# Moving the attention product behind the second up block of a pair, except where a tile's last x is due

**Profiler page.** The page is one execution under the profiler, slowest core; times in us unless marked ns, Lnnn a source line. Parts: engine busy times, 40 slices in busy tenths (PEclk is TensorE's granted clock), DMA queues, the critical chain, the costliest instruction groups (busy, mean ns, idle before and its releaser), DMA issues.

```text
span 1162.5 us, 18743 instructions
## 1 busy us (share of the span) xinstructions
PE 1137.4 (98%) x5808; PEld 918.6 (79%) x5808; DVE 847.8 (73%) x1700; ACT 716.8 (62%) x1486; POOL 535.3 (46%) x561
## 2 busy tenths in 40 slices
PE   6999999999999999999999999999999999999998
PEld 4777888887788877778887877888888888888786
DVE  6676678888898888888878874467944579644766
ACT  6767777778887777777745543455624456344542
POOL 4778855555566566655544333550015520055300
PEclk9999999999999999999999999999999999999999
DMA  5554436555665556664443246768797777976667
GB/s 129 131 137 120 99 109 193 163 152 154 186 177 156 160 157 196 171 179 133 153 140 127 83 120 181 193 192 261 207 251 193 193 236 215 248 213 193 190 196 146
DMA packets 273484, 198.56 MB, mean 171 GB/s; under 512 B 158560, under 2 KB 197600, under 8 KB 273376
## 3 DMA queue, kind: packets, MB, share of 16 engines
q1 hardware_dynamic: 270688, 196.75, 60.3%
q10 hardware_dynamic: 2688, 0.52, 0.2%
HBM read 155.26 MB, written 41.94 MB: 170 GB/s over the span
## 4 chain that ended last, share of the span: by engine, by line
PE 85%; DVE 5%; ACT 4%; issue 3%; SPq 1%; DMA 1%; POOL 0%; DVEq 0%; ACTq 0%; POOLq 0%
PE psum L795 7%; PE psum L777 7%; PE psum L926 7%; PE psum L905 6%; PE psum L779 6%; PE psum L778 6%; PE psum L907 6%; PE psum L906 6%; PE psum L928 6%; PE psum L927 6%; PE psum L797 6%; PE psum L796 6%; PE psum L866 3%; PE psum L830 2%; PE psum L851 2%
## 5 line engine op out<-in xcount | busy, mean ns | idle before, releaser
L674 POOL TENSOR_SCALAR w_out_hi<-w_out_raw 128x512 fp32r<-128x512 f32 x96 | 71.0, 740 | 234.1 <-PE psum L797 229.4
L689 POOL TENSOR_SCALAR probs<-probs,row_inv 128x232 f32<-128x232 f32 (+1 forms) x192 | 147.3, 784 | 38.1 <-DVE row_inv L1370 38.1
L1178 ACT CAST part<-block 128x512 fp32r<-128x512 f32 x168 | 103.2, 621 | 96.6 <-PE psum L928 83.4
L1519 DVE TENSOR_TENSOR part<-block,part 128x512 fp32r<-128x512 f32 x168 | 125.7, 770 | 45.0 <-ACT part L1178 44.3
L795 PE MATMUL psum<-g_hi,w_out_hi 128*128 128x512 f32 x384 | 157.6, 410 | 0.4 <-DVE y_stage L1529 0.4
L747 POOL TENSOR_TENSOR block<-block 128x512 f32<-128x512 f32 x24 | 31.1, 1298 | 269.3 <-ACT block L1140 269.3
L777 PE MATMUL psum<-x_parts,w_in_hi 128*128 128x512 f32 x384 | 151.1, 394 | 3.3 <-ACT hs L1086 2.8
L797 PE MATMUL psum<-g_hi,w_out_lo 128*128 128x512 f32 x384 | 150.3, 391 | 0.0
L796 PE MATMUL psum<-g_lo,w_out_hi 128*128 128x512 f32 x384 | 149.8, 390 | 0.0
L779 PE MATMUL psum<-x_parts,w_in_lo 128*128 128x512 f32 x384 | 149.6, 390 | 0.0
L778 PE MATMUL psum<-x_parts,w_in_hi 128*128 128x512 f32 x384 | 149.6, 390 | 0.0
(11 more groups left out here) (110 smaller groups left out, 2432.0 us busy)
## 6 DMA issues: line engine op xcount, KB each, us to landing
part<-w_dram SPq DMA_DIRECT2D x336, 256.0 KB, 3.0
w_out_raw<-in_moe_w_out_dram SPq DMA_DIRECT2D x96, 256.0 KB, 2.9
w_dram<-y_stage SPq DMA_DIRECT2D x64, 256.0 KB, 2.4
vals<-in_v_dram SPq DMA_DIRECT2D x80, 112.0 KB
w_stage<-in_moe_w_in_dram SPq DMA_DIRECT2D x32, 256.0 KB, 3.3
w_dram<-slot SPq DMA_DIRECT2D x32, 256.0 KB, 3.0
y_dram<-y_stage SPq DMA_DIRECT2D x24, 256.0 KB, 3.7
block<-y_dram SPq DMA_DIRECT2D x24, 256.0 KB, 4.0
```

**Starting point.**

- median of 3 runs: 1163.3 us (1163.27 to 1163.5)
- profiled execution, its own time: 1164.35 us
- its span: 1162.5 us
- TensorE matmul busy: 1137.4 us (98%)
- TensorE weight load: 918.6 us (79%)
- VectorE: 847.8 us (73%)
- ScalarE: 716.8 us (62%)
- GpSimd: 535.3 us (46%)
- TensorE busy in 140 to 240, 240 to 340, 340 to 440 and 440 to 540 us: 100.00, 99.70, 99.90, 99.53 of 100 us
- TensorE busy in 60 to 140 us: 78.55 of 80 us
- TensorE busy in 540 to 640 and 640 to 740 us: 98.61, 97.90 of 100 us
- granted TensorE clock: 0.999

**Reference program.**

```python
def reference(...):                      # B, H, S, D = 4, 8, 768, 64; 3072 tokens
    scores = q @ k.T / sqrt(D) + bias    # ALiBi-like slope bias
    scores = where(is_global | is_local, scores, -1e9)   # 8 global keys, 96 local ones
    a = softmax(scores)
    x = (a @ v)                          # -> (3072, 512)
    h = x @ w_in                         # 512 -> 2048
    y = (h * cos(h)) @ w_out             # 2048 -> 512
    h = maximum(y @ w2_in, 0)            # 512 -> 2048
    return (h * h) @ w2_out              # 2048 -> 512
```

**Modification.** In pairs where the next tile's first up block follows (p % 8 == 6) nothing is moved. In all others with attention `attend(G - 2)` leaves its place behind the scores and goes behind the pair's second up block, in front of `turn_probs(G - 1)`. ScalarE's `round_x` and VectorE's `low_x` for that group go later in their programs as well, `round_x` from ahead of the exponentials to just ahead of `copy_probs`, `low_x` from between `reduces` and the second `angle` to between the first `low_g` and `copy_probs`.

```diff
# TensorE
                 if window and 0 < p and G < GROUPS:
                     scores(G)
-                if window and 0 < p and G - 2 < GROUPS:
+                due = p % PER_TILE == PER_TILE - 2
+                if window and 0 < p and G - 2 < GROUPS and due:
                     attend(G - 2)
                 down(F, window)
                 if F + 4 < STEPS:
                     up(F + 4, window)
+                if window and 0 < p and G - 2 < GROUPS and not due:
+                    attend(G - 2)
                 if window and G - 1 < GROUPS:
                     turn_probs(G - 1)
                 down(F + 1, window)
# ScalarE
-                if window and p > 0 and G - 2 < GROUPS:
+                due = p % PER_TILE == PER_TILE - 2
+                if window and p > 0 and G - 2 < GROUPS and due:
                     round_x(G - 2)
                 if window and 0 < p and G < GROUPS:
                     exps(G)
...
+                if window and p > 0 and G - 2 < GROUPS and not due:
+                    round_x(G - 2)
                 if window and G - 1 < GROUPS:
                     copy_probs(G - 1)
# VectorE
                 if window and G < GROUPS:
                     reduces(G)
-                if window and p > 0 and G - 2 < GROUPS:
+                due = p % PER_TILE == PER_TILE - 2
+                if window and p > 0 and G - 2 < GROUPS and due:
                     low_x(G - 2)
                 if F + 3 < STEPS:
                     angle(F + 3)
...
                 if F + 2 < STEPS:
                     low_g(F + 2)
+                if window and p > 0 and G - 2 < GROUPS and not due:
+                    low_x(G - 2)
                 if window and G - 1 < GROUPS:
                     copy_probs(G - 1)
```

**Effect.** Slower: a run takes 1.2% more time than it did.

The changed kernel took 1177.8 us (median of 4 runs, 1175.39 to 1178.93) against 1163.4 before: ratio 1.0117, 95% interval 1.0099 to 1.0135. It is slower by 14.4 us and lies outside the predicted range. The profiled execution took 1178.93 us with a span of 1177.1 us and a granted clock of 0.997; other executions at a clock of 0.999 took 1177.45 and 1175.39 us, so the clock isn't the cause.

The account below looks back on a forecast made before the run. The prediction took TensorE as the bound, busy 99.5 to 100% from 140 to 540 us. From 1163.4 us it took off about 1 us for up-block waits, with handovers cancelling: 1162.3 us, range 1159.0 to 1165.3.

Parts of the forecast that it names:

- No wait should appear: At the scores: VectorE's copy of the turned probabilities ends 1.55 us ahead of them, so the move adds no wait.
- Handovers cancel: On TensorE, five block changes per pair before and after; 0.1 us each, 3 us either way over 33 pairs, expected to cancel.
- strongest rival: From attend to transposes: an exposed weight load costs 0.1 us in every moved pair, giving 1166 us; slower by over 0.2%: 0.22.
- The 1 us for more time between up blocks: After the second up block: next one 1.02 us later, so ScalarE's hidden-strip copy has more time; about 1 us off.
- The other distance in a pair: The first up-to-up distance shrinks by 1.02 us but was called the roomier one.

**Why the prediction was wrong.**

**The main cause, in two parts.** Moving the attend held up the DMA queue, and it took the attend away from the scores. With the values' loads alone moved behind the queue's other work, the changed kernel fell from 1177.8 to 1168.7 us: 9.1 us are the queue. The old order with the same queue took 1163.2 us, so the other 5.5 us are the attend's new place: a full pair without a stall went from 14.04 to 14.23 us, an estimated 6.3 us of handovers on TensorE if all 33 pairs lost as much. They lost a little less: pairs whose groups have fewer keys are shorter and lost 0.12 to 0.18 us (13.59 to 13.71, 13.89 to 14.07), and TensorE's time without stalls rose by 5.3 us in all, from 512.4 to 517.7. The split is good to a microsecond or so: on the chip of these runs the kernel before took 1164.8 us, and by the ratios (1.0117, 1.0030 and 0.9994) the parts are 10 and 4 us.

**"No wait should appear" was the step that failed.** The prediction argued it from the copy of the turned probabilities alone, which ended 1.55 us ahead of the scores. Who else waits for the attend was not asked. The load of the next values waits until the attend has read its slot. It stands in front of a pair's weight loads and stores in one queue, and its wait grew from 21.1 to 144.3 us. Staged weights landed late (ScalarE and VectorE waited 28.4 us for them, 4.1 before), ScalarE does that work ahead of its exponentials and sines, and some up blocks found their hidden strip not copied: in 75 to 610 us they waited 3.5 us for it in 6 waits, against 0.3 us in one. A like wait of the values' loads alone, put into the old kernel with no engine's order changed, took it to 1178.1 us, which shows that it is enough by itself. The trace follows one such wait through the second matrix's weights to an up block; how the 9.1 us divide among the transfers that came late no run shows. The later places in which ScalarE and VectorE bring out x, a rival cause, remained in the changed kernel with late loads (1168.7 us), whose stalls, the time by which TensorE's blocks exceeded their undisturbed length, were 1.6 us against 2.4 before the change.

**"Handovers cancel" failed too, in part as the prediction named it in its strongest rival.** A handover is the place where one block of matmuls follows another of a different shape. The prediction counted five in a pair before and after and took them as alike, while its rival allowed 0.1 us a pair between the attend and the transposes (1166 us). Two ends lost: the attend starts 0.09 us later behind an up block than the transposes did, and the transposes run 0.10 us longer behind the attend. The scores' handover was the same to an attend and to a down block (0.98 to 0.99 us either way), so nothing was won there. Putting the attend three matmuls away from the scores, with nothing else moved, cost 6.8 us (1172.3 against 1165.4, the ratio 1.0066) and gave pairs of 14.25 to 14.27 us; putting it behind the transposes instead of in front left 1169.0 us. The loss was twice the rival's 0.1 us a pair: the half that the rival named, and as much again at the attend's start.

**The 1 us for more time between up blocks had its source misread.** The prediction took about 1 us off because up blocks wait 1.3 us for the copy of the hidden strip, and an attend between two of them gives the copy more time. But 1.0 of the 1.3 us is one wait of the kernel before that lies behind the last attend (593.6 us), where nothing moves:

```profile
613.90 0.50 PE L777 MATMUL psum<-x_parts,w_in_hi 128*128 128x512 f32 x1 [1.01 <-ACT hs L1086]
```

Only 0.3 us stood where attends were moved, and they went: with late loads the changed kernel has none of these waits there, and keeps the one behind the last attend at 1.2 us. The direction was right, and more time helps more where the copy is late: in the old kernel with the extra wait in the queue the five largest stalls were 1.89 us on average, and the same blocks of the changed kernel, with its queue held for about as long, stalled for 0.75 us. With late loads in both orders the stalls were 2.7 us with the attend in its old place and 1.6 us with it moved. The other distance in a pair, from its first up block to its second, may have a price that the prediction did not count: the first down block comes 1.02 us sooner there, and at a tile's start it waits until the last tile's output has been copied. The changed kernel with late loads has one such wait, and the old kernel none in 75 to 610 us:

```profile
290.13 0.50 PE L795 MATMUL psum<-g_hi,w_out_hi 128*128 128x512 f32 x1 [0.39 <-DVE y_stage L1535]
```

**What stays open.** The trace shows that the attend's weight load (116 rows by 64 columns) starts only with its matmul and leaves 0.35 us idle in front, behind an up block, and that the transposes' (128 rows by 116 columns) is hidden there. It doesn't show why. The Trainium skill, TensorE: Matmul & The Clock Gate, in the section Step-by-step: what each phase is for, says that a weight load is pulled ahead of running matmuls when the row groups don't conflict or when it goes to the background buffer. The trace agrees that some loads are pulled ahead and others aren't, with the numbers above; which of its two conditions the attend fails no run here tells. Also, 2.6 us of the changed kernel's profiled execution lie ahead of the first moved attend, where its order is the old one. An estimated 1.6 us of it is the lower clock, with full matmuls up to 0.43 us apart instead of 0.23. The granted clock was 0.93 in 50 to 75 us in the old kernel with late loads too, behind an idle time of 1.88 us, so the fall is not put down to the change. That kernel was 0.8 us later there than the kernel before, and the changed one with late loads 0.1 us earlier.

**What to carry to other kernels.**

Before an operation is moved later on the busiest engine, list all that waits for it, the DMA queue above all. A load that waits to reuse its slot holds back every transfer issued behind it in the same queue, and belongs behind those that don't need it. A wait read from a profile is a gain only if it lies in the stretch where the change acts. Here the scores and the attend were cheaper side by side than apart, by 0.2 us a pair, so count the pairs of neighbouring blocks, each with its own price from the trace, and not the blocks.

**What the runs showed of the hardware.**

The time from the last matmul of a full block to the first of a short one depended on which short one: 0.23 us for transposes (no loss), 0.32 us for scores (64 rows) and for attends (64 columns). The first full matmul behind an attend held the next one for 0.34 us, whether the attend had followed the scores or full matmuls. Eight transposes took 0.79 us in front of a full block when they came behind one, 0.90 us when they came behind an attend, and 0.97 us when an attend followed.

In the DMA queue a load whose issue waited for an attend held back the issues behind it, though they don't depend on the attend: with 144.3 us of such waits ahead of them, staged weights kept ScalarE and VectorE waiting for 28.4 us, and with the load moved behind them for 2.5 us.
